# Attention probabilities turned by VectorE and twelve DMA moves in place of TensorE transposes, with the mix and two of the token chunks placed anew

## What was changed

The probabilities of the 18 later doubles are no longer transposed by TensorE. VectorE transposes each 32x32 block in place of the six TensorE transposes (one instruction per double), twelve DMA transfers per double (eight from SyncE's queue, four from ScalarE's) carry the blocks off the diagonal to their partitions, and ScalarE copies the four blocks on the diagonal. The mix of a double runs four steps after its scores (before: two), and the mixes that fall at the head of a chunk stand before the value product, which there precedes the gate product. The second chunk is 384 tokens wide and the last 512. The 18 weight preparations are given other steps, and loads of groups and of v are issued at other places.

```diff
-WIDTHS = [FIRST_COLS * UQ, CHUNK, CHUNK, CHUNK, TOKENS - 3 * CHUNK - FIRST_COLS * UQ]
-RING_AT = RING - WIDTHS[0]
+WIDTHS = [FIRST_COLS * UQ, TOKENS - 3 * CHUNK - FIRST_COLS * UQ, CHUNK, CHUNK, CHUNK]
+RING_AT = RING - WIDTHS[0] - WIDTHS[1]
...
+MOVES = [(a, b) for a in range(4) for b in range(4) if a != b]
+SYNC_MOVES, SCALAR_MOVES = MOVES[:8], MOVES[8:]
+MOVES_IN = 12 * 16
...
-PREP_STEPS = [s for s in range(2, 4 * STEPS, 2) if s % 8 != 0]
+PREP_STEPS = [6, 10, 14, 20, *range(2 * STEPS, 4 * STEPS + 4, 2)]
...
+        blocked = place("blocked", A_ATT, [P, P // BLOCK, 2 * UB, BLOCK])
+        turned_bytes = 2 * UB * P * 4
...
+        blocks_t = [place(f"blocks_t{i}", at, [P, P // BLOCK, 2 * UB, BLOCK])
+                    for i, at in enumerate((att_at[0] - turned_bytes, A_ATT + turned_bytes))]
...
+        def mixed_in(s):
+
+
+            n = s // 2 + FIRST_DOUBLES - (1 if s <= 4 else 2)
+            return Double(n) if s % 2 == 0 and s > 0 and s != 6 and n < DOUBLES else None
...
+        def move_blocks(eng, d, moves):
+
+            eng.wait_ge(probs_blocked, d.late)
+            eng.wait_ge(mixed, max(d.n - 1, BATCH_DOUBLES))
+            for a, b in moves:
+                eng.dma_start(blocks_t[d.slot][b * BLOCK:(b + 1) * BLOCK, a, :, :],
+                              blocked[a * BLOCK:(a + 1) * BLOCK, b, :, :]).then_inc(probs_moved, 16)
...
-                if s % 2 == 0:
-                    i = s // 2 + FIRST_DOUBLES
-                    if i + 1 < DOUBLES:
-                        load_v(sp, i + 1)
-                    if i == FIRST_DOUBLES:
-                        load_group(sp, 1, 1)
-                    elif i < DOUBLES - 2 and i % BATCH_DOUBLES >= BATCH_DOUBLES - 2 and i >= BATCH_DOUBLES:
-                        load_group(sp, i // BATCH_DOUBLES + 1, i % 2)
+                i = s // 2 + FIRST_DOUBLES
+                if s % 2 == 0 and i < BATCH_DOUBLES + 2:
+                    load_v(sp, i + 1)
+                elif s % 2 == 0 and BATCH_DOUBLES + 2 < i < DOUBLES:
+                    load_v(sp, i)
+                if s % 2 == 1 and BATCH_DOUBLES <= i < DOUBLES:
+                    move_blocks(sp, Double(i), SYNC_MOVES)
+                to, source = ((q_blocks, q), (k_blocks, k))[s % 2]
+                if i == FIRST_DOUBLES:
+                    load_group(sp, 1, 1, to, source)
+                elif i < DOUBLES - 2 and i % BATCH_DOUBLES >= BATCH_DOUBLES - 2 and i >= BATCH_DOUBLES:
+                    load_group(sp, i // BATCH_DOUBLES + 1, i % 2, to, source)
+                if s in (1, 2):
+                    load_weights(s - 1)
...
-                pe.wait_ge(turned_out, 2 * d.n + 2)
+                if d.natural:
+                    pe.wait_ge(turned_out, 2 * d.n + 2)
+                else:
+                    pe.wait_ge(probs_moved, d.moves)
+                    pe.wait_ge(probs_kept, d.late)
...
-                            mm = pe.matmul(ps[r * HD:(r + 1) * HD, d.mix_bank, p * UQ + i * QB:p * UQ + (i + 1) * QB],
-                                           d.v[:, i, head],
-                                           d.turned[:, r, i * P + p * QB:i * P + (p + 1) * QB],
-                                           start=True, stop=True)
+                            to = ps[r * HD:(r + 1) * HD, d.mix_bank, p * UQ + i * QB:p * UQ + (i + 1) * QB]
+                            turned_probs = d.turned[:, r, i * P + p * QB:i * P + (p + 1) * QB]
+                            if not d.natural:
+                                to = to.rearrange("d (a n) -> d a n", n=BLOCK)
+                                turned_probs = blocks_t[d.slot][:, 2 * p:2 * p + 2, r * UB + i, :]
+                            mm = pe.matmul(to, d.v[:, i, head], turned_probs, start=True, stop=True)
...
-                to_turn = to_mix = mixes = None
+                to_turn = mixes = None
                 for f in range(STEPS):
                     s = c * STEPS + f
-                    d = double_of(c, f)
-                    if f == 0:
-                        pe.wait_ge(mixed_lo, doubles_before(c))
-                    if s > 0:
-                        up(s, f, 0, x_off, w, mixes)
+                    d, to_mix = double_of(c, f), mixed_in(s)
+                    if f == 0 and to_mix:
+                        mix(to_mix, s)
+                        score(d)
+                        up(s, f, 1, x_off, w, to_mix.n)
+                        up(s, f, 0, x_off, w, to_mix.n + 1)
+                    elif s > 0:
+                        up(s, f, 0, x_off, w, doubles_before(c) if f == 0 else mixes)
+                        if d and d.natural:
+                            fill(d)
+                        up(s, f, 1, x_off, w)
+                    else:
+                        pe.wait_ge(mixed_lo, FIRST_DOUBLES)
                     mixes = None
-                    if d and s > 0 and f == 0:
-                        score(d)
-                    elif d and s > 0 and d.natural:
-                        fill(d)
-                    if s > 0:
-                        up(s, f, 1, x_off, w)
-                    if to_mix:
+                    if to_mix and f > 0:
                         mix(to_mix, s + 1)
                         mixes = to_mix.n + 1
-                        to_mix = None
                     if d and f > 0:
                         score(d)
-                    if to_turn and s > 1:
+                    if to_turn and s > 1 and to_turn.natural:
                         turn(to_turn)
                     if f:
                         down(c, s - 1, f - 1, w)
                     if to_turn and s == 1:
                         turn(to_turn)
-                    if to_turn:
-                        to_mix = to_turn
                     to_turn = d
-                if to_mix:
-                    mix(to_mix, s + 1)
                 down(c, s, f, w)
...
+            def keep_blocks(d):
+
+                for a in range(P // BLOCK):
+                    at = slice(a * BLOCK, (a + 1) * BLOCK)
+                    kept = act.copy(blocks_t[d.slot][at, a, :, :], blocked[at, a, :, :])
+                kept.then_inc(probs_kept, 1)
...
+                    if to_turn and not to_turn.natural:
+                        move_blocks(act, to_turn, SCALAR_MOVES)
+                        keep_blocks(to_turn)
+                    if f > 0 and to_mix:
                         mix_hi(to_mix)
-                        to_mix = None
                     if d:
                         exps(d, 0)
                         exps(d, 1)
-                    mix_follows = to_turn and f == STEPS - 1
-                    if prep_at(s - 1) is not None and not mix_follows:
+                    if prep_at(s - 1) is not None:
                         weights_hi(prep_at(s - 1))
-                    if to_turn:
+                    if to_turn and to_turn.natural:
...
+            def block_probs(d):
+
+                dve.wait_ge(normed, 2 * d.n + 2)
+                if d.late > 1:
+                    dve.wait_ge(probs_moved, d.moves - MOVES_IN)
+                    dve.wait_ge(probs_kept, d.late - 1)
+                dve.transpose(blocked[:, :, :, :].rearrange("p b m n -> p m b n"),
+                              probs_a[:, :, :].rearrange("p r (m b n) -> p (r m) b n", b=P // BLOCK, n=BLOCK)
+                              ).then_inc(probs_blocked, 1)
...
-                    mix_now = to_mix
-                    to_mix = None
+                    d, to_mix = double_of(c, f), mixed_in(s)
+                    if f == 0 and to_mix:
+                        mix_lo(to_mix)
...
                         normalise(to_turn, 0, 2)
-                        to_mix = to_turn
+                        if not to_turn.natural:
+                            block_probs(to_turn)
```

More of the change, by code:

```diff
@@ L150, in attention_mlp_program @@
         v_nat = att("v_nat", [P, 2, UB, 4 * HD])
-        nat = QT * 4 * HD * 4
-        v_third = place("v_third", A_ATT + (QK_BUFS + 1) * nat, [P, UB, 4 * HD])
-        far, seq = (A_WC - A_ATT - (QK_BUFS - 1) * nat) // 4, SEQ * 4
+        blocked = place("blocked", A_ATT, [P, P // BLOCK, 2 * UB, BLOCK])
+        turned_bytes = 2 * UB * P * 4
+        v_third = place("v_third", A_ATT + 2 * turned_bytes + SEQ * 4, [P, UB, 4 * HD])
+        far, seq = (A_WC - A_ATT - 2 * turned_bytes) // 4, SEQ * 4
         q_blocks = [place("q_blocks0", A_WC + seq, [P, 2, SEQ]), place("q_blocks1", A_WC + 5 * seq, [P, 2, SEQ])]
         k_blocks = [place("k_blocks0", A_WC + 3 * seq, [P, 2, SEQ]),
-                    place("k_blocks1", A_ATT + (QK_BUFS - 1) * nat, [P, 2, far])]
+                    place("k_blocks1", A_ATT + 2 * turned_bytes, [P, 2, far])]
         q_t = att("q_t", [P, 2, 2, UQ])
@@ L203, in attention_mlp_program @@
         turned, turned_out = sem("turned"), sem("turned_out")
+        probs_blocked, probs_moved, probs_kept = sem("probs_blocked"), sem("probs_moved"), sem("probs_kept")
         mixed, mixed_hi, mixed_lo = sem("mixed"), sem("mixed_hi"), sem("mixed_lo")
```

(42 more changed lines are left out.)

## The program it belongs to

```python
def _attn_ref(q, k, v):                       # (4, 8, 576, 64): batch, heads, tokens, head_dim
    ...
    scores = scale * np.matmul(q, k.transpose(0, 1, 3, 2))
    ...
    mask = (rel >= 0) & (rel < window)        # window = 64
    scores = np.where(mask, scores, -1000000000.0)
    scores = scores - np.max(scores, axis=-1, keepdims=True)
    attn = np.exp(scores)
    attn = attn / (np.sum(attn, axis=-1, keepdims=True) + 1e-09)
    return np.matmul(attn, v)

def _moe_ref(x, w_gate, w_val, w_out):        # 2304 tokens, 512 -> 1536 -> 512
    gate = 1.0 / (1.0 + np.exp(-(x @ w_gate)))
    return (gate * (x @ w_val)) @ w_out

def _moe2_ref(x, w_a, w_b, w_out):            # the same sizes
    return ((x @ w_a) * (x @ w_b)) @ w_out
```

## Where the time went without the edit

| | |
|---|---|
| median of three runs | 928.28 us (928.28 to 928.52) |
| the profiled execution's own time | 928.4 us |
| its span | 926.5 us |
| granted TensorE clock | 1.000 |
| TensorE busy, share of the span | 920.1 us, 99% |
| VectorE busy | 630.5 us, 68% |
| ScalarE busy | 462.9 us, 50% |
| GpSimd busy | 187.0 us, 20% |
| chain that ended last: TensorE | 98% |
| v loads, issue to landing (median) | 6.3 us |

### One profiled run, no edit

How to read it: one execution, slowest core, us unless ns; L and a number is a source line. 1 busy time by engine, 2 the same in 40 slices (tenths; PEclk the granted TensorE clock), 3 DMA queues, 4 the chain that set the end, 5 groups by cost and what they waited for, 6 DMA issues and landing times.

```text
span 926.5 us, 16870 instructions
## 1 busy us (share of the span) xinstructions
PE 920.1 (99%) x6197; PEld 852.9 (92%) x6197; DVE 630.5 (68%) x1314; ACT 462.9 (50%) x914; POOL 187.0 (20%) x270
## 2 busy tenths in 40 slices
PE   8999999999999999999999999999999999999998
PEld 6999988888888888888999999999999999999998
DVE  7698787576676667556667375757676758564757
ACT  7787667665676567434344244515253334334232
POOL 4344343333323225246322000000000000000000
DMA  9999689875998739736853586766887676866663
GB/s 207 253 255 354 177 230 289 226 221 189 263 251 267 215 108 268 266 138 215 316 206 103 207 333 245 261 239 250 302 312 248 245 263 244 325 245 250 229 249 136
DMA packets 175073, 222.36 MB, mean 240 GB/s; under 512 B 108688, under 2 KB 129680, under 8 KB 172688
## 3 DMA queue, kind: packets, MB, share of 16 engines
q1 hardware_dynamic: 158048, 170.42, 57.0%
q0 software_dynamic: 15200, 50.34, 16.7%
q10 hardware_dynamic: 1744, 0.52, 0.3%
HBM read 178.78 MB, written 42.47 MB: 239 GB/s over the span
## 4 chain that ended last, share of the span: by engine, by line
PE 98%; DVE 1%; DMA 0%; issue 0%; ACTq 0%; DVEq 0%
PE ps L748 17%; PE ps L750 16%; PE ps L749 16%; PE ps L889 14%; PE ps L887 14%; PE ps L888 14%; PE ps L740 2%; PE ps L703 2%; PE ps L716 2%; DMA k_nat<-in_k 0%; DVE probs_b L1227 0%; DVE q_t L1265 0%; PE ps L677 0%; PE ps L678 0%; DVE row_inv L1254 0%
## 5 line engine op out<-in xcount | busy, mean ns | idle before, releaser
L748 PE MATMUL ps<-x_hi,gv_hi 128*128 128x512 f32 (+2 forms) x488 | 178.7, 366 | 0.8 <-DVE neg_max L1227 0.8
L750 PE MATMUL ps<-x_hi,gv_lo 128*128 128x512 f32 (+2 forms) x488 | 178.0, 365 | 0.0
L749 PE MATMUL ps<-x_lo,gv_hi 128*128 128x512 f32 (+2 forms) x488 | 177.9, 365 | 0.0
L887 PE MATMUL ps<-xc,wc 128*128 128x384 f32 x504 | 170.2, 338 | 0.0
L888 PE MATMUL ps<-xc,wc 128*128 128x384 f32 x504 | 170.2, 338 | 0.0
L889 PE MATMUL ps<-xc,wc 128*128 128x384 f32 x504 | 170.2, 338 | 0.0
L1413 DVE TENSOR_TENSOR tt<-ps,tt 128x384 f32<-128x384 f32 x108 | 59.1, 556 | 83.5 <-PE ps L889 83.1
L889 PE MATMUL ps<-wc,hc_lo 128*128 128x256 f32 x378 | 106.9, 283 | 0.0
L887 PE MATMUL ps<-wc,hc_hi 128*128 128x256 f32 x378 | 106.9, 283 | 0.0
L888 PE MATMUL ps<-wc,hc_hi 128*128 128x256 f32 x378 | 106.9, 283 | 0.0
L251 POOL DMA_DIRECT2D w_raw<-in_moe_w_gate x60 | 45.7, 762 | 300.7 <-DVE wo_lo L1304 295.0
(11 more groups left out here) (116 smaller groups left out, 1673.0 us busy)
## 6 DMA issues: line engine op xcount, KB each, us to landing
wc<-wprep SPq DMA_DIRECT2D x54, 1024.0 KB, 6.9
wc<-wprep SPq DMA_DIRECT2D x54, 768.0 KB, 5.7
wprep<-p_out SPq DMA_DIRECT2D x18, 1792.0 KB, 7.0
w_raw<-in_moe_w_gate POOLq DMA_DIRECT2D x60, 256.0 KB, 4.1
w_raw<-in_moe_w_val POOLq DMA_DIRECT2D x60, 256.0 KB, 5.0
w_raw<-in_moe_w_out POOLq DMA_DIRECT2D x60, 256.0 KB, 5.2
v_nat<-in_v SPq DMA_DIRECT2D x40, 128.0 KB, 6.3
xr<-x_dram SPq DMA_DIRECT2D x3, 1536.0 KB, 10.2
```

The costliest lines, as they stand in the source:

```text
L748: pe.matmul(dst, w_h, m_h, start=first, stop=False)
L749: pe.matmul(dst, w_h, m_l, start=False, stop=False)
L750: return pe.matmul(dst, w_l, m_h, start=False, stop=last)
L887: pe.matmul(dst, s_h, m_h, start=opens, stop=False, skip_group_check=True)
```

## A guess before measuring

The prediction took TensorE, busy for 99% of the span, to bound the kernel. From 928.3 us it took 11.9 for transposes and added 2.6 for chunk heads and 0.5 for small waits: 919.5 us, range 915.5 to 924.0.

## Measured

Change in run time: +3.2%.

The changed kernel took 958.28 us (median of four runs, 955.51 to 960.25) against 928.4 us before: a ratio of 1.0317 with a 95% interval of 1.029 to 1.0344, so 3.2% slower. The prediction was 919.5 us.

What follows compares the result with a forecast made beforehand.

Steps and rivals of the forecast that it cites:

- The step that failed: Moves on the DMA queues: issued three steps, over 20 us, before the mix reads them, so off TensorE's path.
- small waits: Allowance on TensorE's path for small waits: 0.5 us added to the time.
- The landing time: Moves before the mix: over 20 us of lead against the 6.3 us that a load of v takes to land.
- The transposes: TensorE, between last value and second output matmul: removing six transposes saves 0.66 us a double, 11.9 us over 18.
- The block transpose: VectorE, off the path: 768 columns should take 1.0 us, estimated from 0.67 us for 512.
- The gate products at the chunk heads: TensorE, heads of three chunks: next gate product waits 0.8 to 0.9 us for its bank, 2.6 us in all.
- The way to end slower that was named: Narrow chunks: VectorE or queued moves late, twelve doubles wait 1.2 us each, adding 14.4 us, about 934 us; slower: chance 0.09.

## Review

### Why the prediction was wrong

**The main cause.** The change was forecast to save 9 us and cost 30, because the twelve moves of a double stand in the order of engines that have other work: issuing them takes time there, and what stands behind them comes late. With all moves left out from the third of the 18 later doubles on, the kernel took 926.97 us against 958.28: the moves cost 31.3 us. With the same moves issued by GpSimd it took 935.09 us, so 23.2 us of that are their place on ScalarE and SyncE, and not the bytes that they move. The issues and the landing of the moves in the changed kernel (least, median and most, in ns for the issues):

```profile
L563 SPq DMA_DIRECT2D blocks_t<-blocked x144: 513/591/2618, 67.3 to 388.8; - x144
...
L563 ACTq DMA_DIRECT2D blocks_t<-blocked x72: 514/613/1372, 65.1 to 382.9; - x72
...
DMA to landing us min/median/max: 1.8/2.8/8.9
```

One issue of 24 KB holds ScalarE 0.61 us and SyncE 0.59 us (medians of 72 and 144), so a double takes 4 x 0.61 = 2.4 us from ScalarE and 8 x 0.59 = 4.7 us from SyncE.

**The step that failed** is the one that put the moves off the path: they are issued over 20 us before the mix reads them and land in about 6.3 us, so nothing but 0.5 us of small waits was allowed, where the moves cost 31.3 us. It looked only at the mix. The landing time was not what failed: the moves land in a median of 2.8 us. What had no term was the time of the issues, and what stands behind them:

- On ScalarE the four issues stand ahead of the next weight parts and the next sigmoid, beside four copies of 0.35 us each that replaced one of 0.80 us. In the second chunk ScalarE was at work almost without a rest from 149.09 to 157.81, and the mix waited 2.36 us for the sigmoid. With SyncE's moves left out and ScalarE's kept the kernel took 944.28 us, 17.3 us above the kernel without moves, in which the copies stayed.
- On SyncE the eight issues queue behind weight, v and block loads, and delay those in turn. With ScalarE's moves left out and SyncE's kept it took 942.92 us, 16.0 us above the kernel without moves. Half of that came by way of VectorE, which waits for the moves to empty the single buffer of blocks before it transposes the next double (20.4 us of waits in that kernel): with a second buffer it took 934.87 us. In the whole changed kernel the second buffer gave back 11.1 us, from 958.28 to 947.22. The other half went, by the trace of the kernel with two buffers and without ScalarE's moves, with k's blocks, which came late behind the moves (11.8 us of VectorE's waits); that was not tried apart. SyncE also stood still for VectorE's blocks before its moves, 47.4 us in ten waits of the changed kernel, with its loads behind them. No run takes those waits apart from the issues; before the longest stall, of 5.14 us, the queue had been issuing without a pause from 157.86 to 178.03 but for gaps under 0.5 us.

**It could have been read before.** SyncE's timeline of the kernel before, 239 to 256 us:

```profile
239.12 7.82 SPq L518 DMA_DIRECT2D q_blocks<-in_q  x8
246.98 8.95 SPq L518 DMA_DIRECT2D k_blocks<-in_k  x8
```

Sixteen issues took 16.8 us of that queue, about 1 us each in this stretch (the medians of all such loads are 0.55 and 0.50 us); eight more per double had to find room there, and four had to find it on an engine that also computes. The Trainium skill tells how such a row is to be read, on its page Perfetto Trace Analysis, in the section "DMA Instruction — HWDGE (DVE, Sync)": the time the profile gives a DMA instruction begins when its semaphores are satisfied, spans the making of its descriptors, and ends when the issuing sequencer is free for its next instruction. This case's trace agrees: the four issues that began at 149.84 took 2.92 us, and ScalarE's copies began at 152.81.

**The second miss is the clock.** The forecast counted only idle time. TensorE did the same matmuls in the changed kernel and in the one without moves, but was busy 918.4 us in the first and 909.9 in the second, 8.5 us more. The granted clock was 0.991 on average (0.83 in the 20 us that hold the longest stall) against 0.998. As an estimate from these, the clock gave away 956.3 x 0.009 - 924.6 x 0.002 = 6.8 us more; what made up the rest of the 8.5 us was not traced. The other part of the loss is idle time, 37.9 against 14.7 us; 23.2 + 8.5 is the 31.7 us between the two spans.

**What held.** The transposes cost TensorE 0.67 us a double (forecast 0.66): the distance from the last value to the second output matmul fell from 1.12 to 0.45 us. The block transpose takes 0.98 us (1.0). The gate products at the chunk heads wait 2.2 us in all (2.6). The way to end slower that was named, moves behind other loads and VectorE late, is about half of what happened, and it was given too small a chance; the other half, ScalarE's own time, was not named.

**What was missed beside it.** Without most moves the kernel still ends at 926.97 us, 10.6 us above the 916.4 that the transposes alone would give (928.3 - 11.9). The chunk heads are 2.2 us of it, the last output products of the two narrow chunks, which lost the mix that stood ahead of them, 2.5, and one mix that waited for the moves left in 2.1. Where the rest comes from was not tried apart, nor were the new widths and the new places of the weight preparations undone on their own.

The cause is settled as far as it is the moves and their place. How SyncE's part splits into issues and waits for blocks is open, and the 8.1 us that the moves still cost on GpSimd are read from the trace only, as weight loads that GpSimd issues late behind its moves and its waits for the blocks.

### What to carry to other kernels

Count a DMA issue as an instruction of its engine, at the duration that the trace gives for issues of that kind, and put it into the engine's order with everything that stands behind it; here twelve small transfers a double cost 31.3 us in all, where the transposes they replace cost about 12. Count also what a queue that issues in order holds back while it waits for the data of its next transfer. Before a load or a move is called early enough, look at every wait on its completion, also the one that frees its source buffer, and not only at its reader. Where TensorE has no slack, price a stall at more than its length: after the longest one here the matmuls ran at a lower clock.

### What the runs showed of the hardware

A transfer of 24 KB within SBUF held the issuing queue for 0.59 us (SyncE), 0.61 us (ScalarE) and 0.50 us (GpSimd), medians of 144, 72 and 216 issues. It landed in a median of 2.8 us from SyncE and ScalarE and of 2.9 us from GpSimd. After a stall of 5.14 us the first matmul took 0.66 us in place of 0.33. The block transpose of 128x768 on VectorE took 0.98 us. The costs of the two queues were nearly additive: 17.3 and 16.0 us apart, 31.3 together.
